# Block merges of a delta-rule kernel: keys of the second half-chunk in exchanged order, four 32x32 tiles, two steps per merge

## What was changed

On the host the positions of k, v and beta are put in another order: in the second half-chunk the two blocks of 32 are exchanged. The block that a merge takes from then lies in other rows of SBUF for `par` 1 than for `par` 0, and so do the result and the masks. Each merge step works on eight pairs of heads of both half-chunks; C1 has one tile for both. The number of merge matmuls is the same. In the slots beside the dense layer each merge is two steps of 64 matmuls.

```diff
+    order = np.arange(S).reshape(NCH, 2, 2, BLK)
+    order[:, 1] = order[:, 1, ::-1].copy()
+    k, v, beta = (a[:, :, order.reshape(-1)] for a in (k, v, beta))
...
+    def first_block(par, a):
+        return a + par
+    def last_block(par, a):
+        return a + 1 - par
+    def block_rows(n):
+        return slice(BLK * n, BLK * (n + 1))
+    def block_cols(n):
+        return slice(BLK * (n % 2), BLK * (n % 2 + 1))
...
-        def below_blocks(t, banks=P):
...
-            for par in range(2):
-                if t > 1:
-                    pe.wait_ge(y_copied, 4 * (t - 1) + 2 + par + 1)
-                for i in range(NP):
-                    for a in (0, 2):
-                        ra, rb = slice(BLK * a, BLK * (a + 1)), slice(BLK * (a + 1), BLK * (a + 2))
-                        last = pe.matmul(banks[par][ra, BLK * i:BLK * (i + 1)], Lm[rb, NP * par + i, 0:BLK],
-                                         Xt[rb, NP * par + i, :], start=True, stop=True)
-                last.then_inc(c1_done, 1)
+        def below_blocks(t, groups, banks=P):
...
+            for g in groups:
+                for i, par, a in product(range(8), range(2), (0, 2)):
+                    first, last, p = first_block(par, a), last_block(par, a), NP * par + 8 * g + i
+                    made = pe.matmul(banks[g][block_rows(first), BLK * i:BLK * (i + 1)],
+                                     Lm[block_rows(last), p, block_cols(first)], Xt[block_rows(last), p, :],
+                                     start=True, stop=True)
+                made.then_inc(c1_done, 1)
...
-                for i in range(NP):
-                    for a in (0, 2):
-                        ra = slice(BLK * a, BLK * (a + 1))
-                        last = pe.matmul(banks[par][ra, BLK * i:BLK * (i + 1)], Xn[ra, NP * par + i, :],
-                                         C1[ra, NP * par + i, :], start=True, stop=True)
+        def beside_blocks(t, groups, banks=(P[0], P[0][:, 8 * BLK:])):
...
+                for i, par, a in product(range(8), range(2), (0, 2)):
+                    r, p = block_rows(first_block(par, a)), 8 * g + i
+                    made = pe.matmul(banks[g][r, BLK * i:BLK * (i + 1)], Xn[r, NP * par + p, :], C1[r, p, :],
+                                     start=True, stop=True)
+                made.then_inc(n_done, 1)
...
-            elif s == 23 and more:
-                below_blocks(t + 1)
-            elif s == 26 and more:
-                beside_blocks(t + 1)
+            elif s in (23, 24) and more:
+                below_blocks(t + 1, (s - 23,))
+            elif s in (26, 27) and more:
+                beside_blocks(t + 1, (s - 26,))
```

```diff
+        def copy_C1(t, g, banks=P):
+            act.wait_ge(c1_done, 2 * t + g + 1)
+            after(act, n_done, 2 * (t - 1) + g + 1)
+            act.activation(C1[:, pairs(g), :], per_pair(banks[g], BLK), ACT.Copy).then_inc(c1_copied, 1)
+        def copy_N(t, groups, bank=P[0]):
+            act.wait_ge(n_done, 2 * t + groups[-1] + 1)
+            n = 8 * len(groups)
+            lo = 8 * groups[0]
+            for par in range(2):
+                for a in (0, 2):
+                    r = block_rows(first_block(par, a))
+                    last = act.activation(TT[r, NP * par + lo:NP * par + lo + n, block_cols(last_block(par, a))],
+                                          bank[r, 0:BLK * n].rearrange("p (h d) -> p h d", h=n), ACT.Copy)
+            last.then_inc(n_copied, len(groups))
...
-            elif s == 24 and more:
-                for par in range(2):
-                    copy_C1(t + 1, par)
-            elif s == 27 and more:
-                for par in range(2):
-                    copy_N(t + 1, par)
-            elif s == 28 and t + 2 < NCH:
-                roots(t + 2)
+            elif s in (24, 25) and more:
+                copy_C1(t + 1, s - 24)
+            elif s == 28 and more:
+                if t + 2 < NCH:
+                    roots(t + 2)
+                copy_N(t + 1, (0, 1))
```

```diff
+        def swapped_masks():
+            dve.wait_ge(consts, 4)
+            for n in range(C // BLK):
...
+                dve.tensor_copy(stril[1][r, 0:BLK], before)
+                dve.tensor_copy(stril[1][r, BLK:HC], behind)
...
+                dve.tensor_copy(triu[1][r, 0:BLK], before)
+                last = dve.tensor_copy(triu[1][r, BLK:HC], behind)
+            last.then_inc(swapped, 1)
```

More of the change, by code:

```diff
@@ L64, in delta_tiles @@
             Lm=sb("Lm", [128, 2 * NP, HC]), MT=sb("MT", [128, NP, HC]), TT=sb("TT", [128, 2 * NP, HC]),
-            blocks=[sb(n, [128, 2 * NP, BLK]) for n in ("blk", "Xt", "Xn", "C1")], XT=sb("XT", [128, (BLK + 1) * BLK]),
+            blocks=[sb(n, [128, 2 * NP, BLK]) for n in ("blk", "Xt", "Xn")], C1=sb("C1", [128, NP, BLK]), XT=sb("XT", [128, (BLK + 1) * BLK]),
             prod=sb("prod", [128, BLK * BLK // 4]), R=sb("R", [128, NP, D]), U=sb("U", [128, NP, HC]),
             St=[sb(f"St{p}", [128, NP, HC]) for p in range(2)], y3=sb("y3", [128, TILE]),
-            stril=sb("stril", [128, HC]), triu=sb("triu", [128, HC]), small=sb("small", [128, 10, 2 * NP]))
+            stril=[sb(f"stril{p}", [128, HC]) for p in range(2)], triu=[sb(f"triu{p}", [128, HC]) for p in range(2)],
+            small=sb("small", [128, 10, 2 * NP]))
 def dense_tiles(nc):
@@ L141, in front @@
     Lm, MT, TT, prod, R, U, St, y3 = (delta[n] for n in ("Lm", "MT", "TT", "prod", "R", "U", "St", "y3"))
-    blk, Xt, Xn, C1 = delta["blocks"]
+    blk, Xt, Xn = delta["blocks"]
+    C1 = delta["C1"]
     XT_wide = delta["XT"]
@@ L171, in front @@
     consts, zeros, from_state, root_ready = sem("consts"), sem("zeros"), sem("from_state"), sem("root_ready")
+    swapped = sem("swapped")
     sq_done, ss_done, root_done, norm_step, ng_done, nv_done = (sem(x) for x in (
@@ L437, in copy_left @@
                            banks[par][:, 0:NP * HALF].rearrange("p (h i) -> p h i", h=NP), ACT.Copy).then_inc(left_copied, 1)
-        def copy_C1(t, par, banks=P):
-            act.wait_ge(c1_done, 2 * t + par + 1)
-            after(act, n_done, 2 * (t - 1) + par + 1)
-            for a in (0, 2):
[L443 to L449, removed]
-            for a in (0, 2):
[L451 to L454, removed]
+        def copy_C1(t, g, banks=P):
[12 more added lines that the diff above has]
+            last.then_inc(n_copied, len(groups))
         def copy_U(c, g):
@@ L547, in delta_slot @@
                 place_X(t + 1, (0, 1))
-            elif s == 24 and more:
-                for par in range(2):
-                    copy_C1(t + 1, par)
-            elif s == 27 and more:
-                for par in range(2):
-                    copy_N(t + 1, par)
-            elif s == 28 and t + 2 < NCH:
-                roots(t + 2)
+            elif s in (24, 25) and more:
[4 more added lines that the diff above has]
+                copy_N(t + 1, (0, 1))
         def opening(n):
             if n == 9:
-                for par in range(2):
-                    copy_C1(1, par)
+                for g in range(2):
+                    copy_C1(1, g)
             elif n == 10:
@@ L563, in opening @@
             elif n == 11:
-                for par in range(2):
-                    copy_N(1, par)
+                copy_N(1, (0, 1))
         act.wait_ge(consts, 4)
@@ L570, in _ @@
             h = half_of(half)
-            act.activation(stril[h, :], full_l[h, h], ACT.Copy).then_inc(consts, 1)
-            act.activation(triu[h, :], full_u[h, h], ACT.Copy).then_inc(consts, 1)
+            act.activation(stril[0][h, :], full_l[h, h], ACT.Copy).then_inc(consts, 1)
+            act.activation(triu[0][h, :], full_u[h, h], ACT.Copy).then_inc(consts, 1)
         squares(0)
@@ L583, in _ @@
         roots(1)
-        for par in range(2):
-            copy_C1(0, par, HP)
+        for g in range(2):
+            copy_C1(0, g, HP)
         act.wait_ge(zeros, 4)
-        for par in range(2):
-            copy_N(0, par, HP)
+        for g in range(2):
+            copy_N(0, (g,), HP[g])
         for g in range(2):
@@ L698, in rows_of_L @@
             heads = slice(NP * par + 8 * g, NP * par + 8 * (g + 1))
-            dve.tensor_tensor(Lm[:, heads, :], per_pair(bank, HC), stril[:, :].unsqueeze(1).broadcast_to([128, 8, HC]),
+            dve.tensor_tensor(Lm[:, heads, :], per_pair(bank, HC), stril[par][:, :].unsqueeze(1).broadcast_to([128, 8, HC]),
                               ALU.mult).then_inc(l_done, 1)
@@ L788, in mask_scores @@
             after(dve, y_done, c)
-            dve.tensor_tensor(MT[:, pairs(g), :], per_pair(banks[g], HC), triu[:, :].unsqueeze(1).broadcast_to([128, 8, HC]),
+            dve.tensor_tensor(MT[:, pairs(g), :], per_pair(banks[g], HC), triu[c % 2][:, :].unsqueeze(1).broadcast_to([128, 8, HC]),
                               ALU.mult).then_inc(mt_done, 1)
@@ L978, in opening @@
                 scale_values(1)
+        def swapped_masks():
+            dve.wait_ge(consts, 4)
```

(52 more changed lines are left out.)

## What the kernel has to compute

```python
def _attn_ref(q, k, v, beta):            # q, k, v: (4, 8, 768, 48) float32
    k_n = k / (np.linalg.norm(k, axis=-1, keepdims=True) + 1e-06)
    for t in range(S):
        kt, vt, bt = (k_n[:, :, t], v[:, :, t], beta[:, :, t, None])
        y[:, :, t] = np.einsum('bhd,bhde->bhe', q[:, :, t], state)
        v_old = np.einsum('bhde,bhd->bhe', state, kt)
        state = state + bt[:, :, :, None] * np.einsum('bhd,bhe->bhde', kt, vt - v_old)

def _moe_ref(x, w_in, w_out):            # x: (3072, 384), w_in: (384, 2048)
    h = np.maximum(x @ w_in, 0.0)
    return (h * h @ w_out)

def _moe2_ref(x, w_gate, w1, w2):        # 8 experts, F = 1024
    expert_idx = np.argmax(x @ w_gate, axis=1)
    for e in range(E):
        mask = expert_idx == e
        out[mask] = gate_w[mask, None] * (np.maximum(x[mask] @ w1[e], 0.0) @ w2[e])
```

## The kernel as it stood

| what | value |
|---|---|
| time, median of 3 | 951.38 us (950.99 to 952.17) |
| the profiled execution | 953.72 us, span 952.0 us |
| mean granted TensorE clock | 0.978 |
| PE busy | 909.0 us (95%) |
| DVE busy | 457.2 us (48%) |
| ACT busy | 421.6 us (44%) |
| chain that ended last, by engine | PE 87%, DVE 7%, issue 2%, ACT 1% |

### One profiled run, no edit

The page is one execution under the profiler, slowest core; times in us unless marked ns, Lnnn a source line. Parts: engine busy times, 40 slices in busy tenths (PEclk is TensorE's granted clock), DMA queues, the critical chain, the costliest instruction groups (busy, mean ns, idle before and its releaser), DMA issues.

```text
span 952.0 us, 27195 instructions
## 1 busy us (share of the span) xinstructions
PE 909.0 (95%) x10970; PEld 777.4 (82%) x10971; DVE 457.2 (48%) x948; ACT 421.6 (44%) x753; POOL 194.0 (20%) x146
## 2 busy tenths in 40 slices
PE   4688999999999899999999999999999999999998
PEld 4677777888888688878888887887898989898987
DVE  6999578645864568456822143161223223232221
ACT  4125745654475436553634365722333232233332
POOL 3000000000000000000000023417667641476311
PEclk9689999999999999999999999979999999999999
DMA  8009757654755357534553586507667642462100
GB/s 326 4 9 344 301 191 236 232 180 139 242 180 180 133 155 276 178 134 143 176 180 125 176 315 225 189 33 274 206 202 294 224 161 112 150 249 76 65 24 6
DMA packets 33153, 167.66 MB, mean 176 GB/s; under 512 B 4862, under 2 KB 8100, under 8 KB 27170
## 3 DMA queue, kind: packets, MB, share of 16 engines
q1 hardware_dynamic: 26402, 136.47, 40.3%
q0 software_dynamic: 6560, 29.70, 8.8%
q10 hardware_dynamic: 96, 0.10, 0.0%
HBM read 143.04 MB, written 23.40 MB: 175 GB/s over the span
## 4 chain that ended last, share of the span: by engine, by line
PE 87%; DVE 7%; issue 2%; ACT 1%; DMA 1%; POOL 1%; ACTq 0%; DVEq 0%; POOLq 0%
PE HP L1237 7%; PE ACC L1250 7%; PE HP L1239 6%; PE HP L1238 6%; PE ACC L1251 6%; PE ACC L1252 6%; PE HP L1624 4%; PE ACC L1655 4%; PE ACC L1656 4%; PE ACC L1657 4%; PE HP L1626 4%; PE HP L1625 4%; PE P L1115 3%; PE P L1635 3%; PE AUX L1263 1%
## 5 line engine op out<-in xcount | busy, mean ns | idle before, releaser
L381 POOL TENSOR_TENSOR we_l<-raw_e,we_h 128x768 fp32r<-128x768 f32 x16 | 29.7, 1871 | 583.8 <-ACT we_h L520 583.8
L486 ACT ACTIVATE relu<-HP 128x512 f32<-128x512 f32 x96 | 57.4, 598 | 203.6 <-PE HP L1239 203.6
L802 DVE TENSOR_TENSOR h_l<-h,h_h 128x512 fp32r<-128x512 f32 x96 | 66.4, 691 | 152.9 <-ACT h_h L494 152.9
L1237 PE MATMUL HP<-x_h,ring 128*128 128x512 f32 x288 | 118.1, 410 | 1.7 <-DVE x_l L795 1.7
L1250 PE MATMUL ACC<-h_h,ring 128*128 128x512 f32 x288 | 117.0, 406 | 2.8 <-DVE h_l L802 2.8
L1239 PE MATMUL HP<-x_l,ring 128*128 128x512 f32 x288 | 113.2, 393 | 0.0
L1238 PE MATMUL HP<-x_h,ring 128*128 128x512 f32 x288 | 112.9, 392 | 0.0
L1251 PE MATMUL ACC<-h_h,ring 128*128 128x512 f32 x288 | 112.6, 391 | 0.0
L1252 PE MATMUL ACC<-h_l,ring 128*128 128x512 f32 x288 | 112.6, 391 | 0.0
L1466 POOL TENSOR_TENSOR we_l<-raw_e,we_h 128x1536 fp32r<-128x1536 f32 (+2 forms) x24 | 84.0, 3523 | 20.5 <-DMA we_h<-in_w 20.1
L1568 DVE TENSOR_TENSOR hT_l<-P,hT_h 128x512 fp32r<-128x512 f32 x60 | 38.7, 686 | 95.7 <-ACT hT_h L1517 92.0
(11 more groups left out here) (224 smaller groups left out, 1743.5 us busy)
## 6 DMA issues: line engine op xcount, KB each, us to landing
ring<-w_scratch SPq DMA_DIRECT2D x80, 768.0 KB, 4.4
raw_e<-in_w SPq DMA_DIRECT2D x16, 1536.0 KB, 7.1
w_scratch<-ring SPq DMA_DIRECT2D x16, 768.0 KB, 4.6
we_h<-in_w POOLq DMA_DIRECT2D x6, 1536.0 KB, 9.3
kT<-in_kT SPq DMA_DIRECT2D x6, 1024.0 KB, 7.8
kk<-in_k SPq DMA_DIRECT2D x6, 1024.0 KB, 6.9
qT<-in_qT SPq DMA_DIRECT2D x6, 1024.0 KB, 7.2
we_h<-in_w POOLq DMA_DIRECT2D x6, 1024.0 KB, 6.3
```

What stands on the lines that cost most here:

```text
L1237: pe.matmul(HP[n % 2][:, :], win_h[:, cols], x_h[:, k, :], start=k == 0, stop=False)
```

## A guess before measuring

TensorE was taken to bound the dense stretch. Gains of 7.0 us, 0.1 us four times, 1.1 us and 0.5 us, less a few tenths on ScalarE, made 8.8 us: 942.6 us, range 940.8 to 945.2.

## On the chip

New time over old: 0.9946, so faster.

The changed kernel takes 946.4 us (median of 7 runs, 943.63 to 947.82), the kernel before 951.38 us in the same comparison (7 runs, 947.24 to 954.73). The ratio is 0.9946, with a 95% interval of 0.9925 to 0.9968, so the change saves 5.1 us (3.0 to 7.1): faster, by less than the 8.8 us of the forecast, and the time lies above its range. The profiled execution took 944.57 us, with a span of 942.8 us and a mean granted clock of 0.982.

The account below looks back on a forecast made before the run.

Parts of the forecast that it names:

- The same halving at full clock, 1.07 us less per merge: Dense stretch: four tiles take half the time of two, as in the prologue at half clock; 1.07 us less per merge.
- 0.87 us for a merge in two steps: Chunks 2 to 5 of the dense stretch: each of eight merges, now two steps, saves 0.87 us, together 7.0 us.
- Entry of 0.20 us, and 0.1 us given back beside the gate's matmuls: Each small-group entry costs 0.20 us in the dense stretch; beside the gate's small matmuls 0.1 us may return four times.
- First dense chunk: Merges beside the first dense chunk stay single steps: the first gives 1.1 us, the second nothing, the chain running through ScalarE.
- Prologue, 0.5 us because VectorE works without gaps there: Prologue: two merges lose 3.6 us on TensorE, but VectorE works nearly without a gap, so 0.5 us is counted.
- Issue limit as the way to a slower kernel: Full clock: matmuls limited by issue at 16.8 ns, so halving gives nothing; eight more entries make 953.0 us; chance slower 0.02.
- ScalarE's crowded slot: Square roots and N copies meet in one ScalarE slot, some 2.6 us: at most a few tenths lost per chunk.

## Afterwards

### Why the forecast had the direction right and the size wrong

**What the change does to the time.** The merges' matmuls run on four 32x32 tiles at once instead of two, and 64 records then take 0.56 instead of 1.00 us beyond a fixed part. That is the cause of the measured gain of 5.1 us (3.0 to 7.1): with only the order of the matmuls put back, so that two tiles work at a time, and all else left as changed, the kernel took 0.9998 of the time of the kernel before (0.9962 to 1.0035), where the changed kernel takes 0.9946 (0.9925 to 0.9968), and one double chunk of the dense stretch took 95.74 us instead of 94.31, which is what its four steps of 1.04 instead of 0.68 us add up to. The Trainium skill, TensorE: Matmul & The Clock Gate, Part 3, says that weight loads overlap with running matmuls only where the row group differs; the trace fits this, with twice as many row groups in turn and 1.00 against 0.56 us, but no run separates the weight loads from the matmuls.

**"The same halving at full clock, 1.07 us less per merge": mis-sized.** This is the step that failed. The forecast took from the prologue, at half clock, that four tiles need half the time of two (15.1 against 28.8 ns for a record), and halved the 2.15 us of a merge at full clock. Whole, a merge went from 2.14 to 1.24 us, a gain of 0.90 us. Two things are missing. At full clock the part that goes with the matmuls did not halve: 128 records took 1.12 instead of 2.00 us beyond the fixed part, which is 0.12 us short of the half. And the fixed part of a group, 0.14 us on two tiles and 0.12 us on four, hardly shrank, which is another 0.05 us. That the price by record halves at half clock was right, but in part by luck: the four tiles that the forecast read there were smaller products (16x16 against 32x32), and the merges themselves, at 1.87 us for 123 records, happen to cost the same 15.2 ns.

**"0.87 us for a merge in two steps": mis-sized, with a second fixed part left out.** Two steps pay the fixed part twice: 1.36 us and one more entry of 0.20 us. A merge below the diagonal gained 0.58 us, one beside it 0.69 us. The eight merges gave 5.1 us, where the forecast counted 7.0 and the 0.4 us of the next point.

**Entry of 0.20 us, and 0.1 us given back beside the gate's matmuls: right.** The first dense matmul behind each step takes 0.43 instead of 0.23 us, and 0.34 us behind the gate's matmuls alone, so that a step placed there adds 0.09 us. The Trainium skill, TensorEngine Tiling (Array Packing), Key Properties, says that a change of tiling mode drains TensorE; the trace agrees, with that 0.20 us at each change back to the full array. It also shows 0.11 us without such a change, behind the gate's matmuls, which are on the full array but only 8 columns wide, so not all of the 0.20 us need be the drain. With the merges in one step each, the added entries are saved: the changed kernel with single steps took 0.9918 of the kernel before, against 0.9946 with two, 2.7 us less with overlapping intervals, and its trace has 2.1 us less in the merges.

**First dense chunk: right in kind.** The first merge gained 0.90 us (1.1 forecast), the second nothing, because the chain runs through ScalarE there.

**Prologue, 0.5 us because VectorE works without gaps there: small as forecast, for another reason.** TensorE's merges went from some 3.6 to 1.9 us each, and the first dense matmul started at 74.33 instead of 74.38 us. With the fast order undone in the prologue alone it started at 74.01 us. But VectorE was not what ended last. The chain ran through both merges, before and after. A pause of TensorE of 1.97 us behind the first merge took its gain away (the second merge started at 46.69 instead of 46.63 us), and of the second merge's gain ScalarE's eight copies in a row, 3.1 us, left 0.43 us. VectorE's waits, 0.48 and 0.54 us before, did bound what the prologue could give, and the forecast's small figure came from there. It did not foresee how the merges' gain would be lost, and that it came near is luck.

**A wait that the forecast did not have.** VectorE stops once for 0.31 us more than before, at one place of its program, and TensorE loses 0.36 us to it.

**Issue limit as the way to a slower kernel: did not happen.** At full clock 64 records beyond the fixed part take 0.56 us, 8.8 ns each, against 15.6 ns on two tiles.

**ScalarE's crowded slot: no cost seen.** Square roots and copies of N follow each other in 2.5 us, and TensorE waits for neither in those chunks.

The sum of the corrected terms is 5.1 + 0.9 + 0.05 - 0.36 = 5.7 us, inside the measured 3.0 to 7.1 us. The range of the forecast was also too narrow at its slow end, since the time itself moves from run to run: the kernel before was measured from 946.64 to 959.47 us, and the profiled execution before holds one pause of TensorE with a drop of the clock behind it that cost 4.65 us.

### What to carry to other kernels

When groups of small matmuls are made faster or cut up, split the price of a group in three before halving anything, at the clock at which it will run: the part by matmul (here 1.00 us for 64 records on two tiles, 0.56 us on four), the fixed part of the group (0.12 to 0.14 us), and what the first full-array matmul behind it pays (0.20 us). Only the first shrinks with more tiles, and a cut pays the other two again, unless the piece lands next to another small group. An engine whose timeline has no gaps is not for that reason on the path: in the prologue here the chain of waits ran through the merges and past VectorE, and they gave nothing because a pause and another engine's copies took up what they lost. Read the chain, and what stands right behind the piece that gets shorter. And when two profiles differ by more than the rows of the change explain, look for pauses in one and not in the other before crediting the change.

### What the runs showed of the hardware that was not expected

TensorE pauses inside a group of small matmuls, with no semaphore to wait for, in every profile taken, at the same place of the program: after 7 records of one group of 64, for 1.12 to 1.80 us in six profiles. Where it was 1.12 or 1.13 us (two profiles) the granted clock stayed at 1.00; where it was 1.52 to 1.80 us (four profiles) it fell, to 0.55 over three of the next microseconds in the changed kernel, and the matmuls ran at the 1.2 GHz level for a while. The chain of the kernel with the order undone, with the short pause and full speed behind it:

```profile
422.90 0.36 PE P L1144 x7
423.26 1.12 issue
424.38 1.84 PE P L1144 x57
```

The DMA engines are nearly full while the pauses begin (a share of 0.88 in the three microseconds in which most of the 2.89 us pause lies, of 0.88 and 0.96 in the three ahead of those of 1.80 and 1.13 us), and single packets of the instruction queue move around them. That TensorE waits for its instructions behind other transfers would fit, but no run here tested it; the cause stays open. The Trainium skill, Runtime: NRT & Kernel Launch, Instruction fetch mechanics, calls the cost of crossing from one instruction block to the next mostly hidden; if these pauses are such crossings, the trace disagrees, with up to 2.89 us of pause.

Full DMA engines are not needed for such pauses. In the prologue, with a DMA share of 0.01 to 0.02, TensorE's records come in runs of 128 (with as many weight loads), and between the runs it stops with nothing to wait for. In the changed kernel they start at 35.72, 39.45, 42.80 and 46.69 us, with stops of 1.84, 0.35 and 1.97 us ahead of the last three (the 0.35 us behind a wait for VectorE). The runs start 3.4 to 3.9 us apart, and a merge of 128 records on two tiles takes 3.6 us there: so two tiles nearly fill the distance, and four tiles leave a pause. One or two packets of the instruction queue move in each four microseconds of this stretch. That the pauses are waits for instructions would fit this too, and no run tested it.

In one profile, that of the kernel with single steps, the prologue took 2 us longer than in the changed kernel, though the two have the same instructions there. The windows of its TensorE show why: the clock had risen to full before 60 us and fell back.

```profile
60.00:63.00 3.00, 2.19 (x120) 0.81 0.02 5
63.00:66.00 3.00, 2.85 (x52) 0.50 0.02 5
```

A group of 64 records that takes 2.06 us at full clock took 3.55 us there. In the changed kernel's own profile the clock was 1.00 from 58 us on.
